# Copies moved from VectorE to ScalarE, key and value-mean copies split, and halved last chunks in a fused attention, expert and MLP kernel

### What is the reference?

```python
def _attn_ref(q, k, v):                      # 2 x 8 heads x 768 x 64
    k_sum = k.reshape(B, H, nb, block, D).max(axis=3)
    v_sum = v.reshape(B, H, nb, block, D).mean(axis=3)
    scores_l = scale * np.matmul(q, k.transpose(0, 1, 3, 2))
    mask_l = np.abs(pos[:, None] - pos[None, :]) < window
    scores_s = scale * np.einsum('bhsd,bhnd->bhsn', q, k_sum) + np.log(block)
    scores_all = np.concatenate([np.where(mask_l, scores_l, -1e9), scores_s], axis=-1)
    a = np.exp(scores_all - np.max(scores_all, axis=-1, keepdims=True))
    a = a / (np.sum(a, axis=-1, keepdims=True) + 1e-09)
    return np.matmul(a, np.concatenate([v, v_sum], axis=2))

def _moe_ref(x, modality_id, w_gate, modality_bias, w1, w2):   # 1536 tokens, D 512, F 1024
    logits = x @ w_gate + modality_bias[modality_id]
    e_idx = np.argmax(logits, axis=1)
    # gate_w: softmax probability of the chosen expert
    out[mask] = gate_w[mask, None] * (np.maximum(x[mask] @ w1[e], 0.0) @ w2[e])

def _moe2_ref(x, w_in, w_out):               # 512 -> 2048 -> 512
    h = x @ w_in
    sp = np.where(h > 20.0, h, np.log1p(np.exp(np.minimum(h, 20.0))))
    return (h * np.tanh(sp)) @ w_out
```

### What does the change do?

In the first three key pairs ScalarE copies three of the four parts and VectorE one. The block means are copied to the side operand of tile 0 alone, and GpSimd spreads them to the other five tiles; GpSimd instead of ScalarE clears the side operand of batch 1. The neighbour values of tile 0 are loaded from the input ahead of the value tiles. Two value tiles instead of four are averaged ahead of the first scores. In the tile step the logits come ahead of the query transposes, the second value product comes ahead of the odd keys, and VectorE reduces a key pair one step later. In the MLP ScalarE copies all four row tiles, between its two exponents of chunk 2; chunk 15 of every block is handled in two halves of 256 tokens; and the last block's row tiles 0 and 1 are finished before 2 and 3.

```diff
+        def copies_by_act(m):
+
+            return 3 * (m + 1) if m < KB else 2 * (m + 1) + KB
+
+        def copies_by_dve(m):
+
+            return m + 1 if m < KB else 2 * (m + 1) - KB
...
@@ -290,8 +303,7 @@
 
             r0 = odd * HALF + 2 * WINDOW
             src = bank[r0:r0 + NSUM, at, 0:HG * D].rearrange("p (c d) -> p c d", c=NPAIR)
-            return copy(v_side[b][r0:r0 + NSUM, :, :, odd * D:(odd + 1) * D],
-                        src.unsqueeze(1).broadcast_to([NSUM, T, NPAIR, D]))
+            return copy(v_side[b][r0:r0 + NSUM, 0, :, odd * D:(odd + 1) * D], src)
...
-                    sp.dma_start(pick(v_side[b][r0:r0 + WINDOW, 0:T - 1]),
-                                 pick(vt[0:WINDOW, 1:T])).then_inc(s[f"vside_loaded{b}"], 16)
+                    t0 = 1 if b == 0 else 0
+                    sp.dma_start(pick(v_side[b][r0:r0 + WINDOW, t0:T - 1]),
+                                 pick(vt[0:WINDOW, t0 + 1:T])).then_inc(s[f"vside_loaded{b}"], 16)
...
+            sp.wait_ge(s["side_zeroed0"], 1)
+            for a in range(2):
+                sp.dma_start(v_side0[a * HALF:a * HALF + WINDOW, 0, :, a * D:(a + 1) * D],
+                             v_pairs[0, a, 1, 0:WINDOW]).then_inc(s["vside_first"], 16)
...
+            def spread_means(b):
+
+                pool.wait_ge(s["before_made"], 4)
+                pool.wait_ge(s["sums_spread"], b + 1)
+                pool.wait_ge(s["vsum_copied"], b + 1)
+                pool.wait_ge(s["vsum_copied_dve"], b + 1)
+                for odd in range(2):
+                    r0 = odd * HALF + 2 * WINDOW
+                    mean = v_side[b][r0:r0 + NSUM, :, :, odd * D:(odd + 1) * D]
+                    g.tensor_copy(mean[:, 1:T], mean[:, 0:1].broadcast_to([NSUM, T - 1, NPAIR, D])).then_inc(s["vsum_spread"], 1)
+                    pool.wait_ge(s["vsum_spread"], 2 * b + odd + 1)
+
+            spread_means(0)
+            g.memset(v_side1[:, :], 0.0).then_inc(s["side_zeroed1"], 1)
+
             for m in range(KB, NKT):
...
             spread_sums(1)
+            spread_means(1)
...
             pe.wait_ge(s["means_made"], 4)
-            value_means(0, OB, range(0, 4))
+            value_means(0, OB, range(0, 2))
...
             score(0, 1)
-            value_means(0, OB, range(4, T))
+            value_means(0, OB, range(2, T))
             pe.wait_ge(s["qT_copied"], 1)
...
@@ -809,11 +842,16 @@
                 if is_first:
                     pe.wait_ge(s["vsum_copied"], 1)
                     pe.wait_ge(s["vsum_copied_dve"], 1)
+                    pe.wait_ge(s["vside_first"], 32)
+                if i == 1:
+                    pe.wait_ge(s["vsum_spread"], 2)
                     pe.wait_ge(s["vside_loaded0"], 64)
+                if i == T + 1:
+                    pe.wait_ge(s["vsum_spread"], 4)
                 weigh_values(i, 0)
                 if not is_first:
                     if keys_before is not None:
-                        pe.wait_ge(s["kT_copied_dve"], 2 * keys_before)
+                        pe.wait_ge(s["kT_copied_dve"], copies_by_dve(keys_before - 1))
                     if means_before:
                         pe.wait_ge(s["vsum_copied"], 2)
                         pe.wait_ge(s["vsum_copied_dve"], 2)
@@ -829,24 +867,24 @@
                     pe.wait_ge(s["first_rows_kept"], 1)
                 if more >= 1:
                     score(i + 1, 1)
+                if not is_first:
+
+                    pe.wait_ge(s["scores_made"], 2 * i + 3 if more >= 1 else 2 * i + 1)
+                    logit(i - 1)
                 if more >= 2:
                     if m is not None:
-                        pe.wait_ge(s["kT_copied"], 2 * m + 2)
+                        pe.wait_ge(s["kT_copied"], copies_by_act(m))
                     elif not is_first:
 
                         pe.wait_ge(s["x_made"], i)
                     transpose_q(i + 2)
-                if not is_first:
-
-                    pe.wait_ge(s["scores_made"], 2 * i + 3 if more >= 1 else 2 * i + 1)
-                    logit(i - 1)
-                if m is not None:
-                    pe.wait_ge(s["qT_copied"], i + 3)
-                    turn_keys(m, 1, TBK)
                 if more == 0:
                     pe.wait_ge(s["x_made"], G - 1)
                     turn_first()
                 weigh_values(i, 1)
+                if m is not None:
+                    pe.wait_ge(s["qT_copied"], i + 3)
+                    turn_keys(m, 1, TBK)
 
             tile_step(0, is_first=True)
             for i in range(1, KB + 1):
...
-            for f in range(F2C - LAG, F2C - 1):
-                output(NTB - 1, f)
-
-            f = F2C - 1
-            pe.wait_ge(s["g_lo"], F2C * NTB)
-            for t in range(SUB):
+            def finish_rows(f, t, last_f=False):
+
                 for k, (gp, wp) in enumerate(SPLIT_PRODUCTS):
                     last = pe.matmul(bank[:, OUT0 + t, :], g_split[:, f % 2, gp, t * P:(t + 1) * P], w_split(f)[:, wp, 1, :],
-                                     start=False, stop=(k == 2))
-                last.then_inc(s["last_rows_psum"], 1)
+                                     start=False, stop=(last_f and k == 2))
+                return last
+
+            output(NTB - 1, F2C - 3)
+            pe.wait_ge(s["g_hi"], F2C * NTB - 1)
+            pe.wait_ge(s["g_lo"], F2C * NTB - 1)
+            for t in range(2):
+                finish_rows(F2C - 2, t)
+            pe.wait_ge(s["half_lo"], NTB)
+            for t in range(2):
+                finish_rows(F2C - 1, t, True).then_inc(s["last_rows_psum"], 1)
+            for t in range(2, SUB):
+                finish_rows(F2C - 2, t)
+                if t == 2:
+                    pe.wait_ge(s["g_lo"], F2C * NTB)
+                finish_rows(F2C - 1, t, True).then_inc(s["last_rows_psum"], 1)
...
                 keep_even_keys(m, 2 * m)
+                act.wait_ge(s["kT_odd_psum"], m + 1)
+                keep_keys(a.copy, 1, 0, m, 2 * m + 1).then_inc(s["kT_copied"], 1)
...
             keep_q(0)
-            act.wait_ge(s["twos_made"], 1)
-            a.activation(v_side1[:, :].rearrange("p g c n -> p (g c n)"), twos[:, 0:1].broadcast_to([P, T * NPAIR * P]), ACT.Copy,
-                         scale=0.0).then_inc(s["side_zeroed1"], 1)
             spread_sums(0)
             exponents(0, 0)
+            keep_q(1)
             keep_even_means(0, 6)
-            keep_q(1)
 
             def tile_step(i, is_first=False, more=2, m=None):
...
+            def exps_half(b, h):
+                act.wait_ge(s["hid_psum"], F2C * b + F2C)
+                a.activation(act_e[:, 1, half(h)], bank[:, HIDDEN_BANKS[3], half(h)], ACT.Exp).then_inc(s["hid_exp" if h else "half_exp"], 1)
+
+            def reciprocal_half(b, h):
+                if h:
+                    act.wait_ge(s["g_step"], 4 * (F2C * b + F2C - 1) + 2)
+                else:
+                    act.wait_ge(s["half_step"], 4 * b + 2)
+                done, n = ("act_step", 2 * (F2C * b + F2C - 1)) if h else ("half_act", 2 * b)
...
+            def high_half(b, h):
+                if h:
+                    act.wait_ge(s["g_made"], F2C * b + F2C)
+                else:
+                    act.wait_ge(s["half_made"], b + 1)
+                act.wait_ge(s["out_psum"], F2C * b + F2C - 2)
+                a.copy(g_split[:, 1, 0, half(h)], act_g[:, half(h)]).then_inc(s["g_hi" if h else "half_hi"], 1)
...
-                for t in range(SUB // 2):
-                    a.copy(o_rows[:, t, :], bank[:, t, :]).then_inc(s["out_by_act"], 1)
+                for t in range(SUB):
+                    a.copy(o_rows[:, t, :], bank[:, t, :]).then_inc(s["out_low" if t < SUB // 2 else "out_high"], 1)
 
...
+            def last_chunk(b):
+                for h in range(2):
+                    exps_half(b, h)
+                for h in range(2):
+                    reciprocal_half(b, h)
+                high_g(b, F2C - 2)
...
             with act.Fori(1, NTB) as b:
-                for f in range(F2C):
+                for f in range(F2C - 1):
                     exps(b, f)
-                    reciprocal(b, f)
-                    high_g(*((b, f - 1) if f >= 1 else (b - 1, F2C - 1)))
                     if f == LAG - 1:
                         keep_rows(b - 1)
-            high_g(NTB - 1, F2C - 1)
+                    reciprocal(b, f)
+                    if f >= 1:
+                        high_g(b, f - 1)
+                    else:
+                        high_half(b - 1, 0)
+                        high_half(b - 1, 1)
+                last_chunk(b)
+            for h in range(2):
+                high_half(NTB - 1, h)
...
             def keep_odd_keys(m, at):
                 dve.wait_ge(s["kT_odd_psum"], m + 1)
-                for two in range(2):
+                for two in range(1 if m < KB else 0, 2):
                     keep_keys(d.tensor_copy, 1, two, m, at).then_inc(s["kT_copied_dve"], 1)
...
+                if sums_of is not None:
```

(136 more changed lines are left out.)

23 lines of the change are left out of this document (15 added, 8 removed).

### What does the profiler show before the change?

How to read it: one execution, slowest core, us unless ns; L and a number is a source line. 1 busy time by engine, 2 the same in 40 slices (tenths; PEclk the granted TensorE clock), 3 DMA queues, 4 the chain that set the end, 5 groups by cost and what they waited for, 6 DMA issues and landing times.

```text
span 570.8 us, 9148 instructions
## 1 busy us (share of the span) xinstructions
PE 542.7 (95%) x2950; PEld 437.5 (77%) x2951; DVE 393.4 (69%) x893; ACT 300.5 (53%) x594; POOL 67.2 (12%) x142
## 2 busy tenths in 40 slices
PE   4798999999999999999999999998999999999994
PEld 3577688865888888888877777786888888888883
DVE  6877767878211229611179999999778778887782
ACT  4676677774323339633276656555444445444441
POOL 5100100003433310000400000000300000300002
PEclk9899999999999999999999999999999999999998
DMA  9981422571440008100203323100100000100001
GB/s 195 190 187 46 99 58 70 194 280 48 178 154 19 19 21 315 32 18 18 92 2 110 100 85 98 50 1 1 75 0 1 0 1 0 73 0 0 0 0 75
DMA packets 57630, 41.47 MB, mean 73 GB/s; under 512 B 33408, under 2 KB 47744, under 8 KB 57600
## 3 DMA queue, kind: packets, MB, share of 16 engines
q1 hardware_dynamic: 52912, 34.23, 21.1%
q0 software_dynamic: 2464, 6.83, 3.6%
q10 hardware_dynamic: 2224, 0.04, 0.2%
HBM read 38.32 MB, written 6.30 MB: 78 GB/s over the span
## 4 chain that ended last, share of the span: by engine, by line
PE 71%; DVE 16%; ACT 6%; issue 3%; DMA 2%; POOL 1%; POOLq 0%; ACTq 0%; DVEq 0%; SPq 0%
PE bank L1023 15%; PE bank L1009 14%; PE bank L975 11%; PE bank L955 11%; PE bank L649 5%; DVE w_split_all L1716 3%; PE bank L732 2%; PE bank L700 2%; ACT act_l L1246 2%; DVE act_r L1703 2%; DVE g_split L1729 2%; DVE act_e L1697 2%; ACT act_l L1248 2%; PE bank L750 2%; PE bank L726 2%
## 5 line engine op out<-in xcount | busy, mean ns | idle before, releaser
L1023 PE MATMUL bank<-w_split_all,g_split 128*128 128x512 f32 x564 | 138.9, 396 | 2.1 <-ACT w_raw L1263 1.6
L1009 PE MATMUL bank<-yT,w_split_all 128*128 (+1 forms) x576 | 138.7, 390 | 0.8 <-DVE w_split_all L1716 0.8
L1023 PEld LDWEIGHTS bank<-w_split_all,g_split 128*128 128x128 f32 x564 | 105.6, 189 | 29.1 <-ACT g_split L1256 5.1
L1009 PEld LDWEIGHTS bank<-yT,w_split_all 128*128 128x128 f32 x576 | 108.2, 188 | 23.9 <-issue 1.2
L1657 DVE TENSOR_TENSOR hT_slot<-bank,hT_slot 128x512 fp32r<-128x512 f32 x24 | 16.5, 687 | 92.9 <-ACT hT_slot L1201 92.9
L1246 ACT ACTIVATE act_l<-act_e,twos 128x512 f32<-128x512 f32 x48 | 34.8, 725 | 73.2 <-DVE act_e L1697 73.2
L975 PE MATMUL bank<-e_split,hT_slot 128*128 128x512 f32 x288 | 68.5, 393 | 0.0
L955 PE MATMUL bank<-e_split,xT_slot 128*128 128x512 f32 x288 | 67.4, 390 | 0.0
L955 PEld LDWEIGHTS bank<-e_split,xT_slot 128*128 128x128 f32 x288 | 54.0, 188 | 11.2
L975 PEld LDWEIGHTS bank<-e_split,hT_slot 128*128 128x128 f32 x288 | 53.2, 188 | 10.5
L1240 ACT ACTIVATE act_e<-bank 128x512 f32<-128x512 f32 x48 | 28.6, 596 | 47.8 <-PE bank L1009 47.8
(11 more groups left out here) (253 smaller groups left out, 743.6 us busy)
## 6 DMA issues: line engine op xcount, KB each, us to landing
e_raw<-in_moe_w_dram SPq DMA_DIRECT2D x32, 512.0 KB
w_raw<-in_moe_w_in_dram SPq DMA_DIRECT2D x16, 256.0 KB, 2.7
w_raw<-in_moe_w_out_dram SPq DMA_DIRECT2D x16, 256.0 KB, 3.0
k_raw<-in_k_dram SPq DMA_DIRECT2D x6, 512.0 KB, 6.6
q_raw<-in_q_dram SPq DMA_DIRECT2D x12, 256.0 KB, 3.2
v_tile<-in_v_dram SPq DMA_DIRECT2D x12, 256.0 KB, 5.3
x_store<-x_tile SPq DMA_DIRECT2D x12, 256.0 KB, 3.4
v_side<-v_tile SPq DMA_DIRECT2D x8, 80.0 KB, 3.3
```

The costliest lines, as they stand in the source:

```text
L1009: last = pe.matmul(bank[:, HIDDEN_BANKS[f % 4], :], w_split(f)[:, wp, 0, c * P:(c + 1) * P], yT[:, yp, c, bass.ds(b * TB, TB)], start=(c = ...
L1023: last = pe.matmul(bank[:, OUT0 + t, :], g_split[:, f % 2, gp, t * P:(t + 1) * P], w_split(f)[:, wp, 1, :], start=(f == 0 and gp == 0 and ...
```

### How fast was the old version?

| | before |
|---|---|
| time, median of 3 runs (range) | 572.66 us (570.16 to 572.8) |
| profiled execution, time / span | 572.6 / 570.8 us |
| PE / DVE / ACT / POOL busy | 542.7 / 393.4 / 300.5 / 67.2 us |
| PE busy in 0:10 / 10:20 / 20:30 / 30:40 us | 3.89 / 7.17 / 7.95 / 9.36 us |
| PE busy in 60:90 / 90:120 us | 28.50 / 28.93 us |
| an output group of 12 matmuls on the last chain | 2.72 us |
| longest wait of PE for keys | 5.9 us |
| start of the four last stores | 562.46, 563.75, 565.01, 566.27 us |

### What did the forecast say?

TensorE is busy for most of the span, so only its waits can yield: 3.5 (start) + 2.7 (key steps) + 0.5 (batch 1) + 2.5 (block turn) + 1.4 (tail) = 10.6 us, taken as 9.7. Predicted 563.0 us, range 559.5 to 567.5.

### Faster or slower?

Change in run time: -1.0%.

The changed kernel takes 564.75 us (median of 8 runs, 564.51 to 568.14) against 570.42 us (median of 8, 570.16 to 572.8): a ratio of 0.9896, 95% interval 0.9875 to 0.9918.

A forecast was written before the change was run, and what follows sets the result against it.

The forecast's parts named there:

- forecast gain of 9.7 us: Whole kernel: terms sum to 10.6 us, taken as 9.7 because some of the start may come back.
- Block turn: First output after MLP block 0: 3.6 us lost; copies right after the first exponent should recover about 2.5 us.
- strongest way to 577 us: GpSimd's spreading gates step 1 and the delayed second exponent stalls both block turns: about 577 us; slower by over 0.5%: 0.02.
- Start: Start of attention, paced by VectorE: moved key copies and a smaller means copy win together about 3.5 us.
- The first saving: Start: one key copy for each of three pairs goes from VectorE to ScalarE, about 2.1 us less.
- The second: Start: means copy of 1.76 us after the first scores shrinks to a sixth of its data, about 1.4 us less.
- 0.9 us that the prediction left: Start: some gain may return as waits for values or GpSimd's spreading, so 10.6 us was taken as 9.7.
- Key steps: Three steps that turn keys, period 9.8 us, TensorE's own work about 8.7: about 0.9 us each, 2.7 us.
- two edits: Key steps: logits fill the wait for ScalarE's key copy, maxima leave the step's end; about 0.9 us a step.
- Batch 1: Attention, batch 1: the smaller means copy gives perhaps 0.5 us.
- Tail: End of last block: first row tile no longer waits behind six matmuls of the others; end moves about 1.4 us.

### Why was the prediction right in direction and its sum too large?

The main cause: the measured 5.7 us are three separate waits of TensorE that became shorter, at the turn from MLP block 0 to 1, in the attention stage and in the tail. In executions with a mean granted clock of TensorE of 0.996 or more (by the profiled ones, those in which it did not fall on the way) the kernel before takes 570.3 us. With ScalarE's four early row copies alone it took 568.1 (2.2 us less, one execution), with the attention part alone 568.2 (2.1 less, three), with halves and tail alone 569.0 (1.3 less, one); together 5.6 us, and the whole change took 564.6, 5.7 less. Over all executions the parts are less clear: ratios of 0.9947, 0.997 and 0.9999 for the three, where the second has an interval from 0.9931 to 1.0009.

Faster was right, and 563.0 us was 1.8 us below the measured 564.75, inside 559.5 to 567.5. That it came so close is in part luck. The forecast gain of 9.7 us was against a median of 572.66 us of three executions; eight gave 570.42 and a gain of 5.7. The gain was 4.0 us too large and the time it started from 2.2 us too high, and the one hid a part of the other. Most of the miss lies in attention: its three terms (start, key steps, batch 1) came to 6.7 us, and attention alone gave 2.1.

**Block turn: 2.5 us predicted, 2.2 measured, by a partly wrong reading.** The first output after block 0 had waited 1.62 us for ScalarE's row copies and then taken 4.77 us instead of 2.72, which the prediction put down to VectorE's copies. (From group start to group start it was 4.57 instead of 2.72.) It was mainly the clock: after the wait the granted clock stood at 0.50 from 398.8 to about 402.2 us. With the attention part changed alone the same wait of 1.62 us came and the clock stayed at 1.00; the next group began 3.08 us later and not 4.57. VectorE's copies thus cost 0.36 us and the clock 1.49. From the start of the last hidden chunk before the wait to the start of the next one there were 9.08 us with the fall and 7.58 without it, where 5.44 is usual. So the turn had 3.6 us to give back with the fall and 2.1 without, and the whole time fell by 2.2.

The copies were late because ScalarE's stood behind work that waited for VectorE. The timeline of the kernel before shows it:

```profile
388.83 0.42 DVE L1695 TENSOR_SCALAR act_e<-act_e 128x512 f32<-128x512 f32 x1
...
390.30 2.88 PE L1023 MATMUL bank<-w_split_all,g_split 128*128 128x512 f32 x12
...
393.38 0.42 DVE L1695 TENSOR_SCALAR act_e<-act_e 128x512 f32<-128x512 f32 x1
...
394.56 0.73 ACT L1246 ACTIVATE act_l<-act_e,twos 128x512 f32<-128x512 f32 x1 [2.03 <-DVE act_e L1697]
...
395.16 0.69 DVE L1724 SCALAR_TENSOR_TENSOR act_g<-act_e,bank 128x512 f32<-128x512 f32 x1
...
395.88 0.62 ACT L1256 CAST g_split<-act_g 128x512 fp32r<-128x512 f32 x1
...
396.40 1.07 ACT L1263 COPY w_raw<-bank 128x512 f32<-128x512 f32 x2
...
397.31 1.28 DVE L1736 COPY w_raw<-bank 128x512 f32<-128x512 f32 x2
```

VectorE starts a chunk every 4.55 us here (388.83, 393.38) while TensorE takes 5.44: it is working off a backlog of block 0. ScalarE's copies start at 396.40, behind an activation that had waited 2.03 us for VectorE and behind the cast of VectorE's product, though the rows had been ready since about 393.2, the end of the output group. At the second turn VectorE has caught up, and there was no wait. With all four copies on ScalarE neither turn has one, so the stall at both turns by the delayed second exponent, the prediction's strongest way to 577 us, did not come. The early place alone is not enough: with ScalarE's two copies early but VectorE's two left in place, TensorE waited 1.84 us at the first turn and 1.47 at the second, and the kernel was slower than before (ratio 1.004, 1.0021 to 1.0058). Four copies on ScalarE at the old place were not tried.

**Start: 3.5 us predicted, 1.55 in the trace.** The first saving came: the first scores start at 15.20 instead of 17.27 us, 2.07 less, for 2.1 predicted from one key copy of 0.70 for each of three pairs. The second came too where it was looked for: the means copy fell from 1.76 to 0.43 us, 1.33 less for 1.4. The step that failed is that both go on to the first x tile, less the 0.9 us that the prediction left for waits for values or GpSimd's spreading; both of these came, and they took more.

The value tiles were late: with the scores 2 us earlier, VectorE stood idle for 1.06 us until the means of the last value tile were there (its load was awaited at 18.91 us), where it had not waited for them before. And GpSimd cost through VectorE. The addition `p_eps` took 1.11 instead of 0.17 us in the first half of the heads, beside a copy of GpSimd's spreading, and 2.37 instead of 0.16 in the second, where it ended at 27.21, as GpSimd's clear of batch 1's side operand did at 27.18. This clear had been an activation of 2.77 us on ScalarE, at a time when ScalarE had nothing else. With the clear put ahead of the spreading alone, the second addition took 0.84 us, the first x tile came 1.14 us earlier and the kernel took 563.7 instead of 564.6 us at the same clock (0.3 us of that may be the occasion, as the kernel before took 570.0 beside it and 570.3 earlier). The Trainium skill, "SBUF — State Buffer", section "Who interferes with whom", says that VectorE's `tensor_scalar` can enter a mode with two ports and then, if GpSimd was first, blocks until GpSimd's instruction has ended. The rows agree: both long additions ended within 0.03 us of a GpSimd instruction (23.19 behind the copy that ended at about 23.16, and 27.21), while VectorE's masked scores between them kept their usual 0.34 us.

Part of the 1.55 us also belongs to the profiled execution of before, whose clock was at 0.63 and 0.51 from 16 to 20 us: its first sixteen score instructions took 2.82 us, against 1.52 after, and its first masked scores came 1.78 us after the start of the scores, against 1.08. These 0.70 us are no gain of the change. The first addition on VectorE came 3.08 us earlier, which is 2.07 for the scores, 0.70 for the clock and 1.33 for the means copy, less the 1.06 us for the values. By an estimate from these rows the start gave 1.55 - 0.70, some 0.9 us, at an even clock.

**Key steps: 0.9 us each predicted, 0.26 measured.** In the three tile steps that also transpose a pair of key tiles the period went from 9.77 to 9.51 us. The prediction took TensorE's own work of 8.7 us as the floor and let two edits come near it. Taking the block maxima (1.28 us) off the end of the step did free VectorE, but then another chain of almost the same length set the pace: key transposes, scores, logits of 0.99 us, query transposes, query copy, ScalarE's exponents of 1.84 us, next transposes. So the logits filled the wait for the key copy and lengthened this chain instead, and won nothing. With the query transposes put ahead of them again, the key copies set the pace once more, at a period of 9.43 us, and the ordinary steps fell from 7.33 to 7.24 us. The prediction had no term for the ordinary steps, which the order made 0.09 us longer each.

**Batch 1: 0.5 us predicted, 0.97 measured.** The one step from the last key step to the next x tile, with the smaller means copy and without a key pair's maxima at its start, went from 11.17 (62.58 to 73.75) to 10.20 us (60.22 to 70.42). At the last x tile 2.9 us were left of 1.55 + 3 x 0.26 + 0.97, less about 0.4 for the order of the logits; without the 0.70 us of the clock it is 2.2, and the time at an even clock gave 2.1.

**Tail: 1.4 us predicted, 1.47 measured.** The first of the last stores starts 9.17 us after the start of chunk 12's second product instead of 10.64, and the four stores still follow one another at 1.26 to 1.29 us, so the last one moves as well. With the halves and this order alone it was 9.17 us too. The halves have a price that the prediction left out: alone, they made the wait at the turn 1.99 instead of 1.62 us, and in the full change, with ScalarE's early copies, there is none. By the whole time the halves and the order alone are the least certain part: 1.3 us in one execution, and a ratio of 0.9999 (0.9981 to 1.0017) over ten, nine of which had the low clock.

### What carries over to other kernels?

An engine that works off a backlog makes whatever queues behind its results late; a copy that only waits for TensorE should stand ahead of such work, and all of its parts should, or the wait only changes its name (here from 1.62 us for ScalarE to 1.84 for VectorE). Before putting work on an idle GpSimd, look at which short VectorE instructions run beside it: here one clear of 2.66 us held an addition of 0.16 us for 2.2. When the computation ahead of a stage gets shorter, see when its loads land: here VectorE then stood idle for 1.06 us behind the last value tile. A long matmul group in one trace is to be read with the granted clock beside it before its length is given to another engine.

### What did the runs show of the hardware?

A wait of TensorE of 1.62 us was in one trace followed, 1.3 us after it had begun again, by some 3.4 us at the clock's lower level and in another by none. The same program had executions of 570.3 us at a mean clock of 0.996 to 0.997 and of 572.7 us at 0.989 to 0.990, without any change in the kernel; the profiled executions at 0.990 to 0.992 had two such falls, the ones at 0.995 and more none before TensorE's last matmul. An addition of VectorE on 128 x 4 numbers, usually 0.16 us, took 2.37 beside a clear of GpSimd and 0.84 and 1.11 beside its copies. And the order of two short groups on TensorE had a price of its own: logits and then transposes took 1.47 us, transposes and then logits 1.39.
